# An attention and mixture-of-experts kernel whose opening is reordered: a later wait for the gate weights, and unit 0's hidden rows transposed inside unit 1's first layer

## The diff under test

TensorE no longer waits for the small loads (`g_ln` and the two gate weights, semaphore `gl_in`) before its first step; that wait stands at the transposes of unit 0's hidden rows. These transposes are made after two of the four parts of unit 1's first layer, and not at the end of step 0. In step 0 VectorE makes `xl` of unit 1 right after the product with the exponentials, ahead of the centring. The low parts of pieces 2 and 3 follow `xl` of unit 0 instead of preceding it, and piece 6 is scaled and split by ScalarE one step later, beside piece 7. In the expert stage SyncE asks for the first raw pieces only when all records have been stored.

```diff
-        HIGH_PIECES = {(-2, "begin"): (0,), (-2, "exp"): (1, 2, 3), (-1, "x"): (4,), (-1, "exp"): (5, 6), (0, "x"): (7,)}
-        LOW_PIECES = {(-2, "norm"): (1,), (-1, "pt"): (2, 3)}
+        HIGH_PIECES = {(-2, "begin"): (0,), (-2, "exp"): (1, 2, 3), (-1, "x"): (4,), (-1, "exp"): (5,), (0, "x"): (6, 7)}
+        LOW_PIECES = {(-2, "norm"): (1,), (-1, "x"): (2, 3)}
...
             sp.wait_ge(act_set, 1)
+            sp.wait_ge(rec_st, 16 * NT)
             for i in range(RING - 2):
                 load_raw(RING + i, first_raw[i])
...
                         i = products(H_ps, (xh, xl), FF, lambda part, c0: wts(1, part, 0, c0, HALF), kk, kk == 0, kk == KD - 1)
+                        if isinstance(s, int) and s == 1 and kk == 1:
+                            pe.wait_ge(gl_in, 48)
+                            hidden_rows(0)
                     i.then_inc(mm1_done, 1)
...
-                if has(0):
-
-                    pe.wait_ge(cen_done, s + 1)
-                    if has(-2):
-                        pe.wait_ge(x2T_ev, s - 1)
-                    pe.wait_ge(xl_ev, s + 2 if has(1) else NT)
-                    transposed(T1, [cen[:, HALF + i * P:HALF + (i + 1) * P] for i in range(4)], ident[:, :]).then_inc(th1_tp, 1)
-                    transposed(X_ps, [cen[:, i * P:(i + 1) * P] for i in range(4)], ident[:, :]).then_inc(th0_tp, 1)
+                if has(0) and not (isinstance(s, int) and s == 0):
+                    hidden_rows(s)
...
+            def hidden_rows(s):
+
+                pe.wait_ge(cen_done, s + 1)
+                if not isinstance(s, int) or s >= 2:
+                    pe.wait_ge(x2T_ev, s - 1)
+                pe.wait_ge(xl_ev, min(s + 2, NT) if isinstance(s, int) else s + 2)
+                transposed(T1, [cen[:, HALF + i * P:HALF + (i + 1) * P] for i in range(4)], ident[:, :]).then_inc(th1_tp, 1)
+                transposed(X_ps, [cen[:, i * P:(i + 1) * P] for i in range(4)], ident[:, :]).then_inc(th0_tp, 1)
...
             pe.wait_ge(zeroed, 1)
-            pe.wait_ge(gl_in, 48)
             steps(pe.Fori, step)
...
-                first_low(s, "pt")
...
                     dve.scalar_tensor_tensor(cen[:, :], H_ps[:, :], 1.0, cen[:, :], ALU.mult, ALU.mult, accum_out=sum_t[:, 0:1]).then_inc(he_done, 1)
+                    if isinstance(s, int) and s == 0:
+                        low_rows(s)
                     dve.wait_ge(he_done, s + 1)
...
-                if has(1):
-                    dve.wait_ge(xh_ev, s + 2)
-                    at_least(dve, mm1_done, s + 1)
-                    less(batches(xl[:, :, :]), two_banks(X2), batches(xh[:, :, :]), xl_ev)
+                if has(1) and not (isinstance(s, int) and s == 0):
+                    low_rows(s)
                 first_low(s, "x")
...
+            def low_rows(s):
+
+                dve.wait_ge(xh_ev, s + 2)
+                at_least(dve, mm1_done, s + 1)
+                less(batches(xl[:, :, :]), two_banks(X2), batches(xh[:, :, :]), xl_ev)
```

## The program it belongs to

```python
scores = scale * np.matmul(q_c, k_c.transpose(0, 1, 2, 4, 3))     # B, H = 8, 8; S = 576; D = chunk = 64
attn = np.exp(scores - scores.max(-1)); attn /= attn.sum(-1) + 1e-09
x = np.matmul(attn, v_c)                       # -> 4608 tokens x 512

h = x @ w_in                                   # 512 -> 1024
e = np.exp(h - h_max)
solu = h * (e / (e.sum(-1) + 1e-09))
ln = (solu - mu) / np.sqrt(var + 1e-06) * g_ln
x = ln @ w_out                                 # 1024 -> 512

logits = x @ w_gate                            # 8 experts
e_idx = np.argmax(logits, axis=1)
eom = 1.0 / (1.0 + np.exp(-(x @ w_output_gate)))
h = np.maximum(x[mask] @ w1[e], 0.0)           # for each expert e
out[mask] = gate_w * eom * (h @ w2[e])
```

## The kernel as it stood

| | |
|---|---|
| time, median of 3 | 1058.53 us (1058.3 to 1059.18) |
| profiled execution | 1065.24 us |
| its span | 1063.6 us |
| TensorE (PE) busy | 1022.5 us, 96% |
| VectorE (DVE) busy | 545.7 us, 51% |
| ScalarE (ACT) busy | 402.3 us, 38% |
| GpSimd (POOL) busy | 256.1 us, 24% |
| first and second layer products, by line of the chain | Y_ps 39%, H_ps 38% |

### One profiled run, no edit

How to read it: one execution, slowest core, us unless ns; L and a number is a source line. 1 busy time by engine, 2 the same in 40 slices (tenths; PEclk the granted TensorE clock), 3 DMA queues, 4 the chain that set the end, 5 groups by cost and what they waited for, 6 DMA issues and landing times.

```text
span 1063.6 us, 24432 instructions
## 1 busy us (share of the span) xinstructions
PE 1022.5 (96%) x7341; PEld 849.8 (80%) x7342; DVE 545.7 (51%) x1137; ACT 402.3 (38%) x733; POOL 256.1 (24%) x458
## 2 busy tenths in 40 slices
PE   3899999999999999999999999999999999999996
PEld 3788888888888888888877788888888888888885
DVE  4666757666666767676637434233343332342521
ACT  4543344443444344344322424234333432332521
POOL 5663211212121202112132112212212122212211
PEclk9899999999999999999999899999999999999999
DMA  8442132321222222222023443223233331331110
GB/s 268 173 151 69 62 79 79 79 69 53 75 79 79 51 76 71 79 79 56 15 60 128 161 145 120 99 75 125 99 118 99 110 121 47 108 119 60 37 37 30
DMA packets 42998, 96.72 MB, mean 91 GB/s; under 512 B 9678, under 2 KB 9806, under 8 KB 42960
## 3 DMA queue, kind: packets, MB, share of 16 engines
q1 hardware_dynamic: 31616, 75.51, 22.0%
q0 software_dynamic: 9248, 20.70, 6.1%
q10 hardware_dynamic: 2096, 0.04, 0.1%
HBM read 76.66 MB, written 20.60 MB: 91 GB/s over the span
## 4 chain that ended last, share of the span: by engine, by line
PE 93%; DMA 2%; issue 2%; DVE 1%; ACT 1%; POOL 0%; POOLq 0%; ACTq 0%; DVEq 0%
PE Y_ps L436 39%; PE H_ps L436 38%; PE X L428 8%; PE S L428 3%; PE S L518 2%; PE X L532 2%; PE L_ps L506 1%; DMA wg<-in_moe_w_output_gate 1%; DMA route_table<-rec,posi 1%; DMA xg<-x_rows,slot_rec 0%; POOL route_table L1208 0%; DVE cen L864 0%; DVE nmax_h L855 0%; DVE dl L832 0%; PE L_ps L547 0%
## 5 line engine op out<-in xcount | busy, mean ns | idle before, releaser
L436 PE MATMUL Y_ps<-wx,dh 128*128 128x512 f32 (+1 forms) x1216 | 388.4, 401 | 1.4 <-DVE dl L832 1.4
L436 PE MATMUL H_ps<-wx,xh 128*128 128x512 f32 (+1 forms) x1216 | 335.7, 398 | 0.8 <-issue 0.6
L436 PEld LDWEIGHTS H_ps<-wx,xh 128*128 128x128 f32 x1216 | 224.4, 190 | 44.2 <-ACT xh L657 0.8
L436 PEld LDWEIGHTS Y_ps<-wx,dh 128*128 128x128 f32 x1216 | 221.6, 189 | 45.0 <-issue 1.6
L436 PE MATMUL Y_ps<-wx,dl 128*128 128x512 f32 (+1 forms) x608 | 238.8, 393 | 0.0
L436 PE MATMUL H_ps<-wx,xl 128*128 128x512 f32 (+1 forms) x608 | 188.4, 391 | 0.0
L832 DVE TENSOR_TENSOR dl<-X,dh 128x512 fp32r<-128x512 f32 x152 | 97.5, 683 | 81.1 <-ACT dh L657 81.1
L436 PEld LDWEIGHTS Y_ps<-wx,dl 128*128 128x128 f32 x608 | 114.8, 189 | 25.1
L436 PEld LDWEIGHTS H_ps<-wx,xl 128*128 128x128 f32 x608 | 114.9, 189 | 24.6
L832 DVE TENSOR_TENSOR wx<-stage,wx (+1 forms) x58 | 70.4, 1225 | 123.4 <-ACT wx L803 120.9
L855 DVE TENSOR_REDUCE nmax_h<-H_ps 128x1 f32<-128x1024 f32 x36 | 44.1, 1225 | 93.1 <-PE H_ps L436 93.1
(11 more groups left out here) (189 smaller groups left out, 1010.5 us busy)
## 6 DMA issues: line engine op xcount, KB each, us to landing
stage<-in_experts SPq DMA_DIRECT2D x64, 512.0 KB, 3.9
stage<-in_q SPq DMA_DIRECT2D x36, 256.0 KB, 2.7
stage<-in_k SPq DMA_DIRECT2D x36, 256.0 KB, 2.9
stage<-in_v SPq DMA_DIRECT2D x36, 256.0 KB, 3.5
x_rows<-x SPq DMA_DIRECT2D x36, 256.0 KB, 2.0
stage<-in_moe_w_out SPq DMA_DIRECT2D x4, 512.0 KB, 4.8
stage<-in_moe_w_in SPq DMA_DIRECT2D x3, 512.0 KB, 7.1
slot_rec<-route_table POOLq DMA_DIRECT2D x40, 2.0 KB, 2.4
```

Source lines behind the costliest of these rows:

```text
L436: i = pe.matmul(acc[:, c0:c0 + HALF], x[:, kk, :], w(part, kk * cols + c0), start=first and x is hi and part == 0, stop=last and x is lo)
```

## A guess before measuring

The prediction took TensorE, gapless after about 43 us, as the bound, so the opening set the gain: 5.4 + 1.0 = 6.4 us, less 0.5 for pieces 6 and 7, giving 1052.6 us, range 1050.8 to 1055.5.

## On the chip

The edit saved 0.87% of the run time.

The changed kernel took 1049.69 us (median of 4, 1049.12 to 1050.71), the kernel before 1058.56 us in the same measurement. The ratio is 0.9913, with an interval of 0.9901 to 0.9925: 8.9 us faster. The forecast was 1052.6 us with a range from 1050.8; it had the direction and fell short by 2.9 us.

What follows compares the result with a forecast made beforehand.

Steps and rivals of the forecast that it cites:

- The first scores without the gate weights: Opening: scores start near 5 us, not 11.0, pT is copied near 12, and unit 0's first layer starts 5.4 us earlier.
- The new order: Step 0: xl of unit 1 no longer stands behind the centring and comes about 1 us forward, counted as 1.0 us.
- the moved transposes: Step 0: eight half-speed transposes (1.94 us) move into the layer, but products run at the slow clock instead; nothing more gained.
- The half microsecond taken off for pieces 6 and 7: Opening: these pieces (2.4 us each) delay ScalarE's exponential and make unit 1's dh and dl nearly late; 0.5 us off.
- The raw pieces asked for later bring nothing, as TensorE waits for nothing there: Expert stage: later requests gain nothing, and three known slots of 12 us were expected to hide the delay.
- TensorE works without a gap after 43 us: Whole kernel after the opening: the only wait in the last 200 us is 1.4 us for dl in the last tile.
- Every microsecond by which the first layers end earlier should reach the end: Opening to end: the opening sets what can be gained, and its gain carries through in full.

## Looking back

### Why the prediction was wrong

The main cause of the measured gain is the opening, as forecast: with it alone the kernel took 1051.46 us, 7.2 of the 8.9 us. The forecast missed its range because it gave nothing to the stretch between the two stages, where the change gained about 3.4 us in two ways. In the profiles, apart from the end, 6.8 us ran at half clock in place of 17.0, which is worth up to 5.1 us by their halved speed (an estimate; part of that time TensorE had nothing to do).

- **The first scores without the gate weights.** Forecast: unit 0's first layer 5.4 us earlier. It came 4.8 us earlier (15.96 against 20.75 us) and ended 3.9 us earlier, as it took 8.64 us in place of 7.78, with more of its products at half speed. With the wait for the gate weights moved alone the kernel gained 2.9 us. The path was right, the size too large: the last weight piece ahead of the copy of pT landed at 11.7 us where 11 was estimated (scores started at 5.6 and not 5.0, which is off this chain), and the slower products were left out.
- **The new order.** Forecast: 1.0 us, from `xl` of unit 1 coming forward, and nothing from the moved transposes. The wait ahead of unit 1's layer did shrink by 1.1 us (3.2 to 2.1). But the new order alone gained 3.0 us, since without the full wait TensorE's clock stayed at 1.00 from 30 to 40 us, where it had been 0.70 and 0.62. Work of no use in that wait, in the kernel before, gained 2.7 us with nothing reordered, 2.0 of them in the opening: this was the clock. With `xl` alone put back behind the centring the wait grew by 1.0 us again and the kernel took 1052.44 us, and with the weight pieces alone put back in their old order 1052.05 us. In the changed kernel the two parts together gave 5.6 us by the second layer, against a forecast of 5.9, so the errors nearly cancelled.
- **The half microsecond taken off for pieces 6 and 7.** With the new order alone TensorE waited 0.5 us for `dl` behind those pieces. In the profile of the changed kernel it did not.
- **The step that failed: "The raw pieces asked for later bring nothing, as TensorE waits for nothing there".** The rows behind it began at 860 us, and the sentence that TensorE works without a gap after 43 us was read from them too. The stages meet at 530 to 590 us, where the kernel before waited 2.0 us for `dl` of the last unit and 4.5 us for the gather of slot 3, the next step behind the stored records. With SyncE's new wait for the stored records taken out of the changed kernel the time rose by 1.8 us, from 1049.69 to 1051.46; with it put into the kernel before, the time fell by 1.4 us, hardly clear of noise. The store of the last records took 2.40 us in place of 6.22. Much was given back at once, since the pieces then met the gather (7.36 us in place of 4.68): slot 3's rows arrived 0.9 us earlier, and the other 0.9 us came from a shorter slow stretch behind them, 3.4 us in place of 6.8. With the pieces held back behind the gather too, it took 3.27 us and the kernel 1044.91 us.
- **A term that was missing: the slow clock behind a later wait.** "Every microsecond by which the first layers end earlier should reach the end" was too little. With the opening changed alone, 5.6 us gained by 43 us had become 7.2 us at the end. From the maximum of unit 35 to the arrival of slot 3's rows its chain took 47.2 us in place of 48.8, and behind the wait for `dl` of the last unit the clock stayed at 1.00, where the kernel before had 3.4 us at half clock. This part was luck for the change, as far as the runs show: the wait is 2.0 us long in both, and nothing in the edit touches it. Delaying this kernel by 1.75 us brought the fall back and cost 3.2 us; delaying it by 3.4 us also cost 3.2 us, with the clock at 1.00. But two kernels with the same TensorE program as the changed one up to there fell to 0.83, where the changed one stayed at 1.00. What decides it stays open. Executions of one kernel differ as well: with `xl` put back they ran from 1048.37 us at a mean clock of 0.995 to 1054.86 us at 0.990.

The sum as measured: 5.6 us from the opening itself, 1.6 us from the missing slow stretch, 1.8 us from the later raw pieces, 9.0 against 8.9. The first two are read from one profile each.

The page "TensorE: Matmul & The Clock Gate" of the Trainium skill reckons, in its section "HAM oscillation — how this bites in real kernels", the cost of a slow stretch as its length times one half. By that, as an estimate, 3.4 us at 1.2 GHz would cost 1.7 us; the kernel delayed by 1.75 us of useless work paid 1.4 us beyond that, and the stretch missing between the stages was worth 1.6 us, so the traces agree. The page "DMA: Bandwidth & Descriptors" of the Trainium skill says, in "Queues, rings and completion order", that each DMA engine takes turns between its queues by packets. The trace agrees as far as it goes, as a small transfer slows beside large ones of another queue: 2.40 us alone, 6.22 us beside the raw pieces.

### What to carry to other kernels

Before saying that nothing waits somewhere, find in the trace the lines that the edit touches, and ask for the waits of that stretch; a steady end says nothing of a boundary in the middle. When large loads are held back for a small transfer on the critical chain, follow the chain to its last small transfer: behind the records they gave 1.8 us, behind the gather that follows 4.8 us more. Price a wait of TensorE at its length plus what the clock loses behind it, and widen the range by one such slow stretch for each wait of some 2 us: the same program met it in one execution and not in another.

### What the runs showed of the hardware

- A wait of 2.0 us, the same in length, was followed by a granted clock below 1.00 in some profiles and not in others, also with the same TensorE program up to there: from 530 to 540 us 1.00 in the changed kernel, and 0.83 in the two that differ from it only behind that wait.
- Adding 3.06 us of matmuls that nobody needs to a wait of 3.2 us made a kernel 2.7 us faster (1056.26 against 1058.99), with the granted clock at 1.00 from 30 to 40 us in place of 0.70 and 0.62.
- At the start the rows of the granted clock read 1.00 while products of 512 columns took 0.43 us each; later they take 0.23 us at the same reading. There the durations have to be read.
- In one execution the loop of the dense stage stalled seven times for up to 0.8 us and took 7 us longer in all; no other profile shows it. What made it was not tried.
